# Between the dense tiles and the expert slots: another order of routing work, filler matmuls, and another order of a tile's loads

**Profile.** One profiled execution on the slowest core, in us unless ns is written; L12 is line 12 of the kernel. 1 busy time (PEld: TensorE's weight loads), 2 busy tenths in 40 slices (PEclk: granted clock), 3 DMA queues, 4 the chain that ended last, 5 costly groups with the idle time before them and its releaser, 6 DMA issues.

```text
span 1007.7 us, 25990 instructions
## 1 busy us (share of the span) xinstructions
PE 903.5 (90%) x10379; PEld 772.2 (77%) x10380; DVE 469.6 (47%) x953; ACT 427.5 (42%) x745; POOL 194.9 (19%) x146
## 2 busy tenths in 40 slices
PE   3262999999999999999999999956699999999997
PEld 3262787888878887888888888744599989989897
DVE  6989679656744674567222153240133323222221
ACT  4141646643664357445624465611233333333332
POOL 3000000000000000000000033427266615276311
PEclk9995899999989999999999999957799999999999
DMA  7015659833943395438425867255176535361100
GB/s 308 2 24 199 217 178 336 339 117 114 370 157 100 125 350 189 143 109 290 158 96 191 309 223 289 84 193 152 55 258 238 206 136 187 117 260 72 62 23 6
DMA packets 36893, 175.85 MB, mean 175 GB/s; under 512 B 4574, under 2 KB 7812, under 8 KB 30914
## 3 DMA queue, kind: packets, MB, share of 16 engines
q1 hardware_dynamic: 30242, 144.83, 40.3%
q0 software_dynamic: 6560, 29.70, 8.4%
HBM read 147.76 MB, written 28.12 MB: 175 GB/s over the span
## 4 chain that ended last, share of the span: by engine, by line
PE 82%; DVE 8%; issue 6%; ACT 2%; DMA 1%; POOL 1%; DVEq 0%; ACTq 0%; POOLq 0%
PE HP L1104 7%; PE ACC L1117 7%; PE HP L1105 6%; PE HP L1106 6%; PE ACC L1118 6%; PE ACC L1119 6%; PE ACC L1468 4%; PE ACC L1467 4%; PE ACC L1469 4%; PE HP L1442 4%; PE HP L1443 4%; PE HP L1444 4%; PE P L1453 2%; PE P L1008 2%; DVE prod L676 2%
## 5 line engine op out<-in xcount | busy, mean ns | idle before, releaser
L356 POOL TENSOR_TENSOR we_l<-raw_e,we_h 128x768 fp32r<-128x768 f32 x16 | 31.0, 1942 | 616.1 <-ACT we_h L482 616.1
L725 DVE TENSOR_TENSOR h_l<-h,h_h 128x512 fp32r<-128x512 f32 x96 | 66.2, 690 | 176.7 <-ACT h_h L456 176.6
L448 ACT ACTIVATE relu<-HP 128x512 f32<-128x512 f32 x96 | 57.4, 598 | 201.4 <-PE HP L1106 200.9
L1104 PE MATMUL HP<-x_h,ring 128*128 128x512 f32 x288 | 119.6, 415 | 0.6 <-DVE x_l L718 0.6
L1117 PE MATMUL ACC<-h_h,ring 128*128 128x512 f32 x288 | 117.2, 407 | 0.6 <-DVE h_l L725 0.6
L1105 PE MATMUL HP<-x_h,ring 128*128 128x512 f32 x288 | 113.6, 394 | 0.3 <-issue 0.3
L1106 PE MATMUL HP<-x_l,ring 128*128 128x512 f32 x288 | 113.6, 394 | 0.0
L1118 PE MATMUL ACC<-h_h,ring 128*128 128x512 f32 x288 | 113.1, 393 | 0.0
L1119 PE MATMUL ACC<-h_l,ring 128*128 128x512 f32 x288 | 113.1, 393 | 0.0
L1467 PE MATMUL ACC<-we_h,hT_h 128*128 x248 | 87.1, 351 | 7.1 <-issue 5.7
L1392 DVE TENSOR_TENSOR hT_l<-P,hT_h 128x512 fp32r<-128x512 f32 x62 | 40.1, 687 | 107.5 <-ACT hT_h L1346 98.4
(11 more groups left out here) (195 smaller groups left out, 1686.8 us busy)
## 6 DMA issues: line engine op xcount, KB each, us to landing
ring<-w_scratch SPq DMA_DIRECT2D x80, 768.0 KB, 4.7
raw_e<-in_w SPq DMA_DIRECT2D x16, 1536.0 KB, 6.8
w_scratch<-ring SPq DMA_DIRECT2D x16, 768.0 KB, 5.4
we_h<-in_w POOLq DMA_DIRECT2D x6, 1536.0 KB, 9.2
kT<-in_kT SPq DMA_DIRECT2D x6, 1024.0 KB, 9.0
kk<-in_k SPq DMA_DIRECT2D x6, 1024.0 KB, 8.2
qT<-in_qT SPq DMA_DIRECT2D x6, 1024.0 KB, 9.9
we_h<-in_w POOLq DMA_DIRECT2D x6, 1024.0 KB, 6.0
```

Of the source, the lines that this page charges most:

```text
L1104: pe.matmul(HP[n % 2][:, :], win_h[:, cols], x_h[:, k, :], start=k == 0, stop=False)
```

**Old kernel.**

| what | before |
|---|---|
| measured time, median of 3 | 1009.88 us (1008.4 to 1011.62) |
| profiled execution, its time / its span | 1009.56 / 1007.7 us |
| mean granted TensorE clock | 0.957 |
| TensorE matmul busy | 903.5 us, 90% |
| VectorE, ScalarE, GpSimd busy | 469.6, 427.5, 194.9 us |
| share of the chain that ended last | PE 82%, DVE 8%, issue 6% |
| last dense matmul issued / slot 1's hidden values turned | 653.83 / 717.88 us |
| indirect gathers of rows, median from issue to landing | 31, 4.0 us |
| first gather issued / GpSimd busy with the last one until about | 672.14 / 712 us |

**Reference program.**

```python
k_n = k / (norm(k) + 1e-6)
for t in range(S):                      # (B, H, S, D) = (4, 8, 768, 48)
    y[:, :, t] = q_t @ state
    state = state + b_t * outer(kn_t, v_t - state^T kn_t)
x = y.transpose(0, 2, 1, 3).reshape(3072, 384)
x1 = maximum(x @ w_in, 0)**2 @ w_out    # 384 -> 2048 -> 384
logits = x1 @ w_gate                    # 8 experts
e = argmax(logits);  g = softmax(logits)[e]
out = g * (maximum(x1 @ w1[e], 0) @ w2[e])   # 384 -> 1024 -> 384
```

**Patch.** Logits of the last tile are computed with the k-block outermost, each block waiting only for its own third of x1T. `places` of the last tile is split: the count of each expert goes ahead, the rest behind the first 20 columns of `parts`. `give_slots` makes slot numbers and `parts` in pieces of 8, 12 and 4 columns. `mark_spots` uses one fused operation per column, and two of its tiles move into the last dense blocks. Some of ScalarE's casts of expert weights move two blocks sooner. `stay_awake` issues matmuls whose result nobody reads, 3, 10 and 16 of them, at three places. The list is accumulated in another PSUM bank. The raw weights of expert 2 wait until the first gathered rows have landed. The last slot's hidden values are turned in the middle of the down of the slot before. In a tile's loads, keys go from block 8 to 7, rows from 7 to 8, queries from 10 to 14, the store of x1 from 12 to 13.

```diff
--- before.py
+++ after.py
@@ -180,7 +180,7 @@
     LG = AUX[:, DM:DM + B * NE].rearrange("p (b e) -> p b e", b=B)
     RK = AUX[:, DM + B * NE:DM + 2 * B * NE]
     ADD = AUX[:, DM + 2 * B * NE:DM + 2 * B * NE + NE]
-    LIST = AUX[:, 0:NS]
+    LIST = ACC[0][:, 0:NS]
     LASTC = 2 * NCH - 1
 
     def rows_of(half):
@@ -295,18 +295,18 @@
                 load_w(i + NRING - 2)
             if f == 4 and t + 1 < NCH:
                 values(t + 1)
-            if f == 7 and t < NCH:
+            if f == 7 and t + 2 < NCH:
+                keys(t + 2)
+            if f == 8 and t < NCH:
                 rows(t)
             if f == 9 and t < NCH:
                 load_x(t)
-            if f == 8 and t + 2 < NCH:
-                keys(t + 2)
-            if f == 10 and t + 1 < NCH:
-                queries(t + 1)
             if f == 11 and t + 2 < NCH:
                 keys_T(t + 2)
-            if f == 12 and dt >= 1:
+            if f == 13 and dt >= 1:
                 store_x1(dt - 1, x1[:, :, :])
+            if f == 14 and t + 1 < NCH:
+                queries(t + 1)
             if t == NCH - 1 and f in (12, 14):
                 expert_raw(0, f // 2 - 6)
             if t == NCH and f in (6, 9):
@@ -575,9 +575,11 @@
                 delta_slot(t, 2 * f + 1)
             if t == NCH and f < 8:
                 expert_hi(f)
-            elif t == NCH and f >= 9:
+            elif t == NCH and 9 <= f < 13:
                 expert_hi(f - 1)
-        expert_hi(15)
+            elif t == NCH and f in (13, 14):
+                for i in range(2 * f - 14, 2 * f - 12):
+                    expert_hi(i)
         sums(NCH - 1)
         exponentials(NCH - 1)
         act.wait_ge(up_done, NF1 * NCH)
@@ -761,15 +763,19 @@
             after(dve, x1_done, B * t)
             dve.reciprocal(gate[:, :], total[:, :]).then_inc(gate_done, 1)
 
+        def count(t):
+            dve.wait_ge(ranked, t + 1)
+            then(dve.tensor_tensor(filled[(t + 1) % 2][:, :], filled[t % 2][:, :], ADD, ALU.add))
+
         def places(t):
 
-            dve.wait_ge(ranked, t + 1)
+            if t < NCH - 1:
+                count(t)
             cols = slice(B * t, B * (t + 1))
             mine = picked[:, cols, :].bitcast(F32)
             over = steps[:, 1:NCOL].unsqueeze(1).broadcast_to([128, B, NCOL - 1])
             then(dve.tensor_tensor(rank[:, :, :], RK.rearrange("p (b e) -> p b e", b=B),
                                    over_columns(filled[t % 2][:, :]), ALU.add))
-            then(dve.tensor_tensor(filled[(t + 1) % 2][:, :], filled[t % 2][:, :], ADD, ALU.add))
             then(dve.tensor_tensor(rank[:, :, :], rank[:, :, :], mine, ALU.mult))
             then(dve.tensor_reduce(place[:, :], rank[:, :, :], AX.X, ALU.add))
             then(dve.tensor_tensor(past[:, :, :], place[:, :].unsqueeze(2).broadcast_to([128, B, NCOL - 1]), over,
@@ -782,11 +788,21 @@
 
             dve.wait_ge(placed, t + 1)
             n = B * t % (KD * B)
-            mine = here[t // KD][:, n:n + B, :]
-            then(dve.tensor_tensor(mine, spots[:, :].unsqueeze(1).broadcast_to([128, B, 128]),
-                                   spot[:, B * t:B * (t + 1)].unsqueeze(2).broadcast_to([128, B, 128]), ALU.is_equal))
-            dve.tensor_tensor(mine, mine.bitcast(F32), token[:, B * t:B * (t + 1)].unsqueeze(2).broadcast_to([128, B, 128]),
-                              ALU.mult).then_inc(here_done, 1)
+            for c in range(B * t, B * (t + 1)):
+                last = dve.tensor_scalar(here[t // KD][:, n + c - B * t, :], spots[:, :], spot[:, c:c + 1],
+                                         token[:, c:c + 1], ALU.is_equal, ALU.mult)
+            last.then_inc(here_done, 1)
+
+        def give_slots(begin, lo, hi):
+
+            n, cols = hi - lo, slice(lo, hi)
+            mine = relu[1][:, 0:n * NE].rearrange("p (c e) -> p c e", e=NE)
+            then(dve.tensor_tensor(mine, picked[:, cols, :].bitcast(F32), begin.unsqueeze(1).broadcast_to([128, n, NE]),
+                                   ALU.mult))
+            then(dve.tensor_reduce(slot[:, cols], mine, AX.X, ALU.add))
+            then(dve.tensor_tensor(slot[:, cols], slot[:, cols], line[:, cols], ALU.add))
+            dve.tensor_tensor(parts[:, cols, :], slot[:, cols].unsqueeze(2).broadcast_to([128, n, NS]),
+                              slot_no[:, :].unsqueeze(1).broadcast_to([128, n, NS]), ALU.is_equal).then_inc(parts_done, 1)
 
         def slots():
 
@@ -796,7 +812,6 @@
             need, end, begin = (free[:, 256 + NE * n:256 + NE * (n + 1)] for n in range(3))
             slot_e = relu[1][0:1, 256:256 + NSLOT]
             all_past = h2[0][0:1, 0:NSLOT * NE].rearrange("p (s e) -> p s e", e=NE)
-            mine = relu[1][:, 0:NCOL * NE].rearrange("p (c e) -> p c e", e=NE)
             full = filled[NCH % 2]
 
             then(dve.tensor_tensor(ge, full[:, :].unsqueeze(2).broadcast_to([128, NE, NCOL]),
@@ -806,18 +821,12 @@
             then(dve.tensor_tensor(sums, lower[:, :, :], need.unsqueeze(1).broadcast_to([128, NE, NE]), ALU.mult))
             then(dve.tensor_reduce(end, sums, AX.X, ALU.add))
             then(dve.tensor_tensor(begin, end, need, ALU.subtract))
-            then(dve.tensor_tensor(mine, picked[:, :, :].bitcast(F32), begin.unsqueeze(1).broadcast_to([128, NCOL, NE]),
-                                   ALU.mult))
-            then(dve.tensor_reduce(slot[:, :], mine, AX.X, ALU.add))
-            then(dve.tensor_tensor(slot[:, :], slot[:, :], line[:, :], ALU.add))
             dve.wait_ge(up_done, NF1 * NCH)
-            for n in range(0, NCOL, NLIST):
-                cols = slice(n, n + NLIST)
-                if n == NCOL - NLIST:
-                    mark_spots(NCH - 1)
-                dve.tensor_tensor(parts[:, cols, :], slot[:, cols].unsqueeze(2).broadcast_to([128, NLIST, NS]),
-                                  slot_no[:, :].unsqueeze(1).broadcast_to([128, NLIST, NS]),
-                                  ALU.is_equal).then_inc(parts_done, 1)
+            give_slots(begin, 0, NLIST)
+            give_slots(begin, NLIST, NCOL - B)
+            places(NCH - 1)
+            mark_spots(NCH - 1)
+            give_slots(begin, NCOL - B, NCOL)
             then(dve.tensor_tensor(all_past, slot_no[0:1, 0:NSLOT].unsqueeze(2).broadcast_to([1, NSLOT, NE]),
                                    end[0:1, :].unsqueeze(1).broadcast_to([1, NSLOT, NE]), ALU.is_ge))
             then(dve.tensor_reduce(slot_e, all_past, AX.X, ALU.add))
@@ -928,14 +937,14 @@
                 places(dt - 1)
             if t == NCH and f < KD:
                 mark_spots(f)
+            if t == NCH and f >= 14:
+                dve.wait_ge(x1_out, 16 * NCH)
+                mark_spots(f - 11)
             if t < NCH:
                 delta_slot(t, 2 * f + 1)
-        dve.wait_ge(x1_out, 16 * NCH)
-        for t in range(KD, NCH - 1):
-            mark_spots(t)
         choose(NCH - 1)
         gates(NCH - 1)
-        places(NCH - 1)
+        count(NCH - 1)
         slots()
 
     @block.tensor
@@ -1152,12 +1161,17 @@
                 last = pe.transpose(bank[:, 128 * m:128 * (m + 1)], x1T[:, m, C * b:C * (b + 1)], ident[:, :])
             last.then_inc(turn_done, 1)
 
+        def stay_awake(n):
+
+            for _ in range(n):
+                pe.matmul(ACC[2][:, :], h_h[1][:, 0:128], h_h[1][:, :], start=True, stop=True)
+
         def lists():
 
             for c in range(NCOL):
-                if c % NLIST == 0:
-                    pe.wait_ge(parts_done, c // NLIST + 1)
-                    pe.wait_ge(here_done, NCH if c == NCOL - NLIST else NCH - 1)
+                if c in (0, NLIST, NCOL - B):
+                    pe.wait_ge(here_done, NCH - 1 if c < NCOL - B else NCH)
+                    pe.wait_ge(parts_done, 1 if c == 0 else 2 if c == NLIST else 3)
                 t = c // B
                 n = c % (KD * B)
                 last = pe.matmul(LIST, here[t // KD][:, n, :], parts[:, c, :],
@@ -1239,15 +1253,23 @@
             if t < NCH:
                 delta_slot(t, 2 * f + 1)
         down(NCH - 1, NF1 - 1)
-        for b in range(B):
-            gate_logits(NCH - 1, b)
+        pe.wait_ge(placed, NCH - 1)
+        for m in range(KD):
+            pe.wait_ge(x1T_done, KD * (NCH - 1) + m + 1)
+            for b in range(B):
+                last = pe.matmul(AUX[:, DM + NE * b:DM + NE * (b + 1)], x1T[:, m, C * b:C * (b + 1)], wg[:, m, :],
+                                 start=m == 0 and b == 0, stop=m == KD - 1 and b == B - 1)
+        last.then_inc(lg_done, B)
+        stay_awake(3)
         pe.wait_ge(relu_done, NF1 * NCH)
         for b in range(2):
             turn(NCH - 1, b, turn_bank[b])
         ranks(NCH - 1)
         for b in range(2, B):
             turn(NCH - 1, b, turn_bank[b])
+        stay_awake(10)
         lists()
+        stay_awake(16)
 
 
 def expert_layer(nc, ctx, block, banks, routed, tiles, experts, w1, w2, x1_scratch, ident, ids, control, out):
```

(9 more changed lines are left out.)

**Forecast.** TensorE was taken to bound both large stages. Gains of up to 6.7 us between them, or 3.3 us if the rest is waited away, less 0.9 us at the end, gave -2.4 to -5.8, taken as -4: 1005.9 us, range 1002.5 to 1009.2.

**Outcome.** About level: a run takes 0.32% more time than it did.

The changed kernel takes 1012.2 us (median of 42 runs, 1008.55 to 1015.54), the kernel before, on the same chips, 1009.06 us (42 runs, 1006.52 to 1013.39). The ratio is 1.0032, with a 95% interval of 1.0025 to 1.0039: slower by about 3.1 us, where a gain of 4 us was forecast.

What follows compares the result with a forecast made beforehand.

Steps and rivals of the forecast that it cites:

- the new order of a tile's loads: Dense stage: TensorE waits for no load there, so nothing was expected from reordering a tile's loads.
- The part between the stages: Chain of small steps between the two large stages: up to 6.7 us gained, 3.3 us if the rest is waited away.
- the routing order: Between the stages, up to the token numbers: 3.3 us gained, the logits included.
- the held-back weights: Where the first gathered rows land: holding back expert 2's weights is worth 1 to 1.5 us.
- the filler matmuls: First up: 6.28 us should become about 4.2 if fillers keep the full clock, 2 us gained.
- The list's last step: Before the token numbers: of 24 list matmuls taking 5.30 us, only the last four stay behind VectorE's work.
- the logits with the k-block outermost: Between the stages: two thirds of the 24 logit matmuls (2.85 us) hide behind the copies, saving about 2 us.
- the other two terms: Between the stages: expert 2's weights held back, 1 to 1.5 us; first up at full clock through filler matmuls, 2 us.
- The gain waited away: First down, 697 to 716 us: if slow issue ends with the gathers, only their earlier start counts, 3.3 us.
- The last slot's turn in the middle of the down: At the end: the 0.87 us turn stands before the down's end while hT_h still waits, 0.9 us lost.
- The way to the other side that I named: Held-back weights collide with gathers, stretch slow issue by 5 us or more: about 1012 us; slower by over 0.3% had 0.06.

**Why the prediction was wrong.**

The forecast was 1005.9 us (range 1002.5 to 1009.2), a gain of 4 us; measured were 1012.2 us and a ratio of 1.0032, a loss of 3.1 us.

**The main cause of the loss: the store of x1, one block later, in the dense stage.** With this line alone moved in the old kernel it took 1.9 us more (ratio 1.0019, 1.0005 to 1.0033); with all loads in the new order 2.2 us more (1.0022, 1.0013 to 1.0031); and the changed kernel with the loads in the old order was back at the time of before (0.9994, 0.9984 to 1.0004). What it does is to be seen at one place: TensorE stops with three 32x32 matmuls to go, for 1.9 us in the kernel before (1.7 us in the changed kernel with the old order), and for 4.4 or 4.7 us in the four kernels with the late store. Its 16,384 byte instruction packet starts at 281.93 us before and at 286.57 us after, each time as a burst of transfers ends, and in all eight traces the matmuls go on 2.2 to 2.4 us behind the packet's start. That the packet queues behind the transfers of the store and of the weight load issued just before it is inferred from these times; that the store's place causes the longer stop is shown.

The step of the prediction that failed is "in the dense stage it waits for no load, so I expect nothing from the new order of a tile's loads". The first half was right, as far as the profile names what is waited for. The second half put the new order at nothing, and it cost 2.2 us in the old kernel and 3.8 us in the changed one. The list of waits had a line "issue: 1.9, 1, 1.9" in the middle of the dense stage, and I passed over it because no load stood in it. Instructions are loads too. The Trainium skill, "Runtime: NRT & Kernel Launch", section "Instruction fetch mechanics", says that instructions come in 16 KiB blocks over a DMA queue of the engine's own, and that crossing a block is "mostly hidden". The block size agrees with the trace (16,384 bytes); at this place it is not hidden, at 1.9 us even before the change.

**The part between the stages: right in direction, a third to half of the size.** This is the second step that failed. I added up to 6.7 us (the terms give 6.3 to 6.8) for the routing order, the held-back weights and the filler matmuls together, and 3.3 us up to the token numbers even if all else was waited away; with the loads and the last slot's turn put back, all of it together was worth 1.7 us (0.9983, 0.9974 to 0.9992). The trace of the changed kernel shows 2.85 us less between the last block's h_l and the token numbers, but that h_l itself comes 0.87 us later behind the block before, so 1.98 us are left. The list's last step fell from 5.30 us to 1.00 us, as forecast. One saving was mis-sized: I gave 2 us to the logits with the k-block outermost, but the logits stand on TensorE behind the last down and could only drop the 0.69 us wait for x1T; they still took 2.74 us (2.85 before). One cost was missed: the marks that moved into the last dense blocks. VectorE needs 4.20 us for four of them there, beside GpSimd's work, and 1.11 us later, alone, and the last block's h_l stands behind them. VectorE in the changed kernel (650 to 657 us), and then later (630 to 675 us):

```profile
650.91 4.20 DVE L792 TENSOR_SCALAR here_x<-spots,spot,token 128x128 fp32r<-128x128 f32 x4
655.03 0.68 DVE L727 TENSOR_TENSOR h_l<-h,h_h 128x512 fp32r<-128x512 f32 x1
```

```profile
668.82 1.11 DVE L792 TENSOR_SCALAR here_x<-spots,spot,token 128x128 fp32r<-128x128 f32 x4
```

The 4.20 us are two marks of 1.88 us and two of 0.33 us. Each of the first two begins within 0.05 us of the start of a GpSimd subtraction of 1.85 us (650.86 and 652.66 us) and ends 0.1 us behind its end. That put the last block 0.87 us later (from 3.19 to 4.06 us behind). The Trainium skill, "SBUF — State Buffer", section "Who interferes with whom", says that a tensor_scalar can take the port pair that VectorE shares with GpSimd, and that whoever starts first blocks the other; the trace agrees, 4.20 us against 1.11 us. Of the other two terms the trace of the changed kernel shows 1.05 us (the first rows are turned 4.08 us behind the first gather, for 5.13 us) and 1.40 us (first up 4.88 us for 6.28 us) of the 1 to 1.5 and 2 us forecast; no run takes the weights or the filler matmuls out alone.

**The gain waited away: right, with one wait more than I saw.** From about 695 to 716 us, while GpSimd gathers rows, TensorE issues one matmul of slot 0's down in 1.4 to 2.8 us. I said that if this slow issue ends with the gathers, only their earlier start counts. The changed kernel began that down 1.58 us sooner (691.92 for 693.50 us) though its first gather went out 1.21 us later, and slot 1's hidden values were turned 0.29 us later (717.97 for 717.68 us). In the six kernels whose gathers run in one go that turn comes 44.6 to 45.5 us behind the first gather, while the down's start moves from 18.6 to 22.6 us behind it: the gathers, not the down's start, set the time. ScalarE waits for them too: in the kernel before it stands idle for 17.81 us and copies slot 1's hidden values, which the turn needs, only at 716.01 us, 0.9 us behind the last packet of the gathers. With the gathers of slots 16 to 30 held until the first down was done, that down ran at full pace and the kernel before fell by 7.7 us (0.9924, 0.9897 to 0.9952); but both waits came back with the held gathers, TensorE's from 714 us in a later pass of the loop, and ScalarE's for 16 us. So the faster first up and the weights held back earned little. How gathers in flight hold up TensorE and ScalarE was not settled.

**The last slot's turn in the middle of the down: right.** I gave it a loss of 0.9 us. Taking it out of the changed kernel with the old loads saved 1.1 us (0.9994 to 0.9983), and in the traces the last two downs start 7.33 us apart for 6.50 us. ScalarE has to copy the down's result and may overwrite hT_h only when that down is done, so turning earlier frees nothing and puts 0.87 us in front.

**The sum.** -1.7 us for the part between the stages, +1.1 us for the turn and +3.8 us for the loads are differences of successive ratios, so that they give the measured +3.2 us by construction. The one independent figure, 2.2 us for the loads put into the old kernel, would give +1.6 us; the other 1.6 us is not explained by a run, though it is within the uncertainties of the ratios (about 1 us each) and the traces show the same sign (the store's place costs 3.4 us at its block in the changed kernel and 2.3 us in the old one). Between the forecast of -4 us and +3.2 us lie 7.2 us: 3.8 us are the loads, and 3.4 us the oversized gains between the stages, since without the loads only -0.6 us was measured. The way to the other side that I named, held-back weights that stretch the slow issue to 1012 us, gives nearly the right time by luck: the slow issue ended with the last gather, as before.

**What to carry to other kernels.**

A line "issue" in the waits of the bottleneck engine, in a long unrolled stage, can be a place where an instruction block arrives late, as the 1.9 us here; look for the instruction packet beside it, and at which transfers are on the DMA engines there before any store or load is moved, even one that nobody waits for. Before crediting a saving to a chain, look for what ends last further down, on every engine that the next step needs; here gathers at one in 1.30 us fixed the time of slot 1, whatever came sooner. Turning or loading earlier helps only if the buffer that it feeds is free earlier.

**What I had not expected of the hardware.**

- A 768 KB store one block later costs TensorE 2.5 to 2.8 us of idle time at one place (4.4 to 4.7 us for 1.9 us), although no instruction of TensorE waits for that store. No other wait for "issue" in the dense stage of the changed kernel is over 0.6 us.
- The clock follows small things. Around the end of that stop the granted clock falls to 0.5, for 3.4 us in the two kernels whose stop is 1.7 us and for 6.8 us in the six whose stop is 1.9 us or more. At the last slot of the changed kernel with the old loads it is 0.5 for 3.4 us, behind an idle time of 2.10 us (1.28 us in the kernel before); the changed kernel itself has the same idle time there and keeps its full clock.
- With the 29 filler matmuls and the tighter routing the clock stays up in part: between the stages it is at 0.5 for 6.8 us (from 669.0 us) in place of 23.9 us (from 658.9 us). In the four kernels with fillers it is 6.8 to 17 us, in the four without 23.9 to 27.3 us; that the fillers do it was not tested alone. The stretch of 23.9 us at 0.5 from about 696.5 us stays, in both kernels, with the slow issue.
- Gathers of 128 rows at about 150 GB/s slow TensorE to one matmul in 1.4 to 2.8 us in the first pass of a loop. The second pass can run beside them at full pace (31 matmuls in 5 us at clock 1.00), and the third was slowed again, with up to 1.50 us of idle time in front of a matmul. The same gathers hold ScalarE for 16 to 22 us.
